# Attention, gated experts and channel mixing on one core: one block for the common steps and the last experts, global tokens loaded first, tokens split chunk by chunk

## The chip, the cores and the metric

The kernel runs on one core of one Trainium2 chip. Its time is the device time of one execution in microseconds; lower is better.

## The reference, cut to what matters

```python
def reference(...):
    # 1. attention: B=4, H=8, 512 local and 32 global tokens, head size 64
    out_g = sm(scale * q_g @ k_all.T) @ v_all            # 32 global queries see all 544 keys
    s_ll = where(|i - j| <= 32, scale * q_l @ k_l.T, -1e9)
    out_l = sm(concat(scale * q_l @ k_g.T, s_ll)) @ v_all
    x = concat(out_g, out_l)                             # (4, 544, 512)
    # 2. four experts of causal attention, head size 64, the top 2 of 4 per token
    logits = x @ w_gate;  w = softmax over the 2 largest
    for e in range(4):
        ye = sm(causal(scale * (x @ wq[e]) @ (x @ wk[e]).T)) @ (x @ wv[e]) @ wo[e]
        out += where(e chosen, w_e, 0) * ye
    # 3. channel mixing of x = out with the token before it
    xk, xr = mu_k * x + (1 - mu_k) * x_prev, mu_r * x + (1 - mu_r) * x_prev
    return sigmoid(xr @ w_r) * (relu(xk @ w_k) ** 2 @ w_v)
```

## The kernel before

Every fp32 product of the experts and of the mixing is made of three passes over operands that are split in two parts (high and low, `XH`/`XL` for the tokens): `three_passes`, lines 39 to 41. ACT makes the high part by a copy, and DVE or POOL the low part by a subtraction.

The program has three blocks. Each engine runs its own list of instructions in a block, in the order written, and all engines meet at its end.

**Block 1** (`attention_and_experts`, blocks from L1247) has 53 steps `t`. A unit of attention (12 per batch: four pairs of heads in two halves, and two units of global queries per half batch) is scored at step t, exponentiated at t+1, turned at t+2 (`LAG_TURN`), multiplied by V at t+3 and turned back into `xP` at t+4. Keys, queries and global tokens are themselves turned by TensorE in `turn(t)`, at the steps that `K_AT`, `Q_AT` and `G_AT` say; `G_AT = {3: 1, 9: 2}` puts the global tokens of a batch's second half at step 3 of 12, that is t = 15 for batch 1. From t = 17 on the steps are *common*: step t also does slot s = 0..11 of the experts of batch b, `b, s = divmod(t - 17, 12)`, for batches 0, 1 and 2. A batch's slots are: 0 and 3 queries, 1 and 4 keys, 2 values, from 3 on nine units of scores, and in 5 to 8 the output product of the batch before (`output`, kept in `xP` by ACT at L1049).

Before slot 0 of batch b (TensorE waits in `first`, L933) all 4 chunks of its tokens are split: ACT in `split_hi` (L638), DVE in `split_lo` (L737), at the steps that `x_split_at` gives: one chunk of 544 columns at t = 10, one at 11, two at 16, then each 12 steps later. The expert weights of batch 0 are split at t = 11 to 18, two pieces of 16 a step (`split_weights`, L644 on ACT, L378 on POOL): `WQ` at 11 and 12, `WK` at 13 and 14, `WV` at 15 and 16, `WO` at 17 and 18.

SyncE issues all loads in one order, `attention_sync`. A load waits only for the buffer that it fills: four buffers of pairs (`QKn`), two of global tokens (`Gn`), two of V (`VW`), and copies within `VW` that wait for their own loads (L336).

**Block 2** (`last_experts`, from L1388) is the 12 slots of batch 3 alone. Beside them the weights of the mixing are loaded (`raw_b`), split by ACT (L1447) and POOL (L1487), one piece a slot, and the first 256 tokens are mixed by DVE: `mix` is a difference of neighbours (`step`, L1355) and then four multiply-adds (L1358), for `mu_k` in slot 5 and for `mu_r` in slot 7. ACT and DVE split the mixed tokens in slots 6 to 9 (L1436, L1459). TensorE multiplies them by `w_k` (`hidden`, 12 products of 256 columns for each pair (g, k)) in slots 9 and 10 and between the last units, then does the last eight output products.

**Block 3** (`channel_mix_phase`, from L1529) has nine rounds of 256 tokens: `hidden` for g = 0..3, of which g = 0, 1 of the first round come from block 2; relu, square and split on ACT and DVE; the gate product; and the product with `w_v`, for which block 3's first round also splits `w_v`.

Of the kernel before, what the change touches and what calls it, by code (L numbers as in the profile page):

```python
# [19 lines left out]
ALU = mybir.AluOpType  # L20
ACT = mybir.ActivationFunctionType
AX = mybir.AxisListType
P = 128
# [233 lines left out]
def attention_sync(nc, sp, keep, a, e, ins):  # L257
# [51 lines left out]
    for b in range(1, B):  # L309
        load_global(b, 0)  # L310
        load_pair(4 * b)
        load_pair(4 * b + 1)
        if b == 1:
            load_v(b, 0)
            load_projection(0)
            load_projection(1)
            copy_v(sp, a, b, 0)
            load_values_and_outputs()
            load_pair(4 * b + 2)
        else:  # L320
            load_pair(4 * b + 2)
            load_v(b, 0)
            copy_v(sp, a, b, 0)
        load_global(b, 1)
# [235 lines left out]
def attention_scalar(nc, act, keep, a, e, banks):  # L560
# [90 lines left out]

def x_split_at(t):

    return {10: (0,), 11: (1,), 16: (2, 3)}.get((t - 10) % UNITS + 10, ()) if t >= 10 else ()


def attention_vector(nc, dve, keep, a, e, banks):
# [75 lines left out]
    def split_lo(t):  # L733
        for dc in x_split_at(t):
            b = (t - 10) // UNITS
            dve.wait_ge(keep.x_hi, DC * b + dc + 1)
            nc.vector.tensor_tensor(keep.XL[:, dc, 0:S], keep.xP[:, dc, 1 + S * b:1 + S * b + S], keep.XH[:, dc, 0:S],  # L737
                                    ALU.subtract).then_inc(keep.x_lo, 1)
# [40 lines left out]
def experts_tensor(nc, pe, keep, a, e):  # L779
# [153 lines left out]
    def first(b, s):  # L933
        if s == 0:
            pe.wait_ge(keep.x_lo, DC * b + DC)
# [306 lines left out]
def attention_and_experts(nc, keep, e, ins):  # L1242

    with ExitStack() as stack:
        a = attention_memory(keep, Memory(nc, stack))
        keep.attention = a
        with nc.Block() as block:  # L1247

            @block.sync
            def _(sp):  # L1250
                attention_sync(nc, sp, keep, a, e, ins)

            @block.gpsimd
            def _(pool):
                at, ex = attention_pool(nc, pool, keep, a, e), experts_pool(nc, pool, keep, e)
                at.keys_global(-1)
                at.keys_global(0)
                copy_v(pool, a, 0, 0)
                ex.set_up()
                for t in range(STEPS):  # L1260
                    if t:
                        at.keys_global(t)
                    if t == 4:
                        copy_v(pool, a, 0, 1)
                    if shared(t):
                        ex.scale(*slot_of(t))
                    at.split_weights(t)

            @block.tensor
            def _(pe):  # L1270
                at, ex = attention_tensor(nc, pe, keep, a, e), experts_tensor(nc, pe, keep, a, e)
                keep.banks = at
                pe.wait_ge(a.pool_set, IDENTITIES)
                pe.wait_ge(a.dve_set, 1)
                at.turn(-1)
                pe.wait_ge(a.dve_set, 3)
                for t in range(STEPS):
                    at.turn_probs(t)
                    if not shared(t):
                        at.weigh(t)  # L1280
                        at.scores(t)
                        at.turn(t)
                        at.turn_back(t)
                        continue
# [436 lines left out]
```

## Time and profile before

| | |
|---|---|
| median of 3 runs | 630.64 us (628.83 to 631.39) |
| the profiled execution | 631.75 us, of which the span is 630.0 |
| busy, share of the span | TensorE 90%, its weight loads 75%, DVE 51%, ACT 44%, POOL 17% |
| mean granted TensorE clock | 0.965 |
| block 1 | to 309 us |
| block 2 | 309 to 388 us |
| block 3 | 388 us to the end |

In the rows below PE is TensorE and PEld its weight loads, DVE VectorE, ACT ScalarE, POOL GpSimd and SPq SyncE's queue. In a timeline a row is a start, a length, an instruction or a run of like ones with what it writes and reads, and in brackets the idle time before it and what ended it. A granted clock of 1.00 is 2.4 GHz, 0.50 is 1.2 GHz; a stretch's figure is the mean of the two over it.

### The profile page before, as it was taken

The page shows a single profiled execution, that of the slowest core. Times are in us where ns is not written, and L with a number is a line of the kernel's source. Part 1 is how long each engine was busy: PE and PEld are TensorE (multiplying, and loading weights), DVE is VectorE, ACT ScalarE, POOL GpSimd, SP SyncE. Part 2 cuts the span into 40 slices and gives each one's busy share as a digit, 9 for nine tenths or more (in the row PEclk, how much of TensorE's full clock was granted, in tenths as well). Part 3 has the DMA queues.
Part 4 walks back from the last instruction along what each step waited for, and adds up shares of the span by engine and source line. Part 5 has one row for each costly group of instructions (what it writes and reads, how often), then busy time and mean ns, then how long its engine had stood idle before and what let it go on. Part 6 is the DMA issues. An engine that isn't in the chain of part 4 may idle for free. (4 is left out here: it accounts for less than half of the span.)

```text
span 630.0 us, 15122 instructions
## 1 busy us (share of the span) xinstructions
PE 569.9 (90%) x6100; PEld 475.1 (75%) x6100; DVE 321.6 (51%) x791; ACT 275.5 (44%) x721; POOL 105.4 (17%) x184
## 2 busy tenths in 40 slices
PE   4785799887999979999598898999999999999997
PEld 3564588555886858877496677798988989898986
DVE  4476335757366574564327543863735445363411
ACT  2477445665457573574335545522314131330401
POOL 4203221223003121032225461200000000000000
PEclk9699699999999999999799889999999999999999
DMA  6979653316124050000212310000000000000000
GB/s 156 181 174 228 149 116 91 68 34 159 35 54 105 6 118 2 3 2 2 68 34 69 95 72 1 1 35 17 18 34 1 34 0 34 18 18 33 1 34 17
DMA packets 75429, 36.53 MB, mean 58 GB/s; under 512 B 68320, under 2 KB 68320, under 8 KB 75360
## 3 DMA queue, kind: packets, MB, share of 16 engines
q1 hardware_dynamic: 74656, 33.23, 21.5%
q0 software_dynamic: 704, 2.33, 1.5%
q8 instruction: 49, 0.80, 0.5%
q14 instruction: 20, 0.16, 0.1%
HBM read 21.77 MB, written 4.46 MB: 42 GB/s over the span
## 5 line engine op out<-in xcount | busy, mean ns | idle before, releaser
L1588 ACT ACTIVATE square<-bank_S 128x512 f32<-128x512 f32 (+1 forms) x35 | 20.0, 573 | 140.9 <-PE bank_S L41 138.9
L39 PE MATMUL bank_S<-XH,w_kL 128*128 128x256 f32 (+1 forms) x280 | 78.7, 281 | 2.3 <-ACT square L1588 1.4
L40 PE MATMUL bank_S<-XL,w_kH 128*128 128x256 f32 (+1 forms) x280 | 78.4, 280 | 0.0
L41 PE MATMUL bank_S<-XH,w_kH 128*128 128x256 f32 (+1 forms) x280 | 78.4, 280 | 0.0
L39 PEld LDWEIGHTS bank_S<-XH,w_kL 128*128 128x128 f32 x280 | 52.9, 189 | 3.1 <-ACT square L1588 1.6
L39 PE MATMUL bank_W<-w_vH,HL 128*128 128x512 f32 x136 | 53.2, 391 | 0.7 <-DVE HL L1637 0.7
L40 PEld LDWEIGHTS bank_S<-XL,w_kH 128*128 128x128 f32 x280 | 52.9, 189 | 0.4
L40 PE MATMUL bank_W<-w_vL,HH 128*128 128x512 f32 x136 | 53.0, 390 | 0.0
L41 PE MATMUL bank_W<-w_vH,HH 128*128 128x512 f32 x136 | 53.0, 390 | 0.0
L41 PEld LDWEIGHTS bank_S<-XH,w_kH 128*128 128x128 f32 x280 | 52.9, 189 | 0.0
L1647 DVE TENSOR_TENSOR square<-square 128x512 f32<-128x512 f32 (+1 forms) x36 | 24.7, 689 | 42.5 <-ACT square L1588 42.3
L1234 POOL TENSOR_SCALAR scratch<-scratch,rinv_m,coef 128x128 f32<-128x128 f32 (+3 forms) x64 | 43.9, 695 | 0.0
L1664 DVE TENSOR_TENSOR gate<-bank_W,gate 128x512 f32<-128x512 f32 x17 | 11.8, 691 | 61.7 <-PE bank_W L41 61.7
L599 ACT ACTIVATE probs<-probs,nmax 128x128 f32<-128x128 f32 x128 | 40.5, 391 | 3.0 <-DVE nmax L700 3.0
L1029 ACT ACTIVATE scratch<-bank_S,nmax_m 128x128 f32<-128x128 f32 (+3 forms) x64 | 32.8, 518 | 16.1 <-DVE nmax_m L1169 16.0
L1226 POOL TENSOR_TENSOR waited<-rinv_m 128x2 f32<-128x2 f32 x36 | 7.0, 193 | 193.3 <-DVE rinv_m L1187 193.3
L1095 DVE COPY scratch<-bank_U 128x512 f32<-128x512 f32 (+3 forms) x36 | 18.4, 510 | 35.7 <-PE bank_U L896 33.5
L696 DVE TENSOR_TENSOR probs<-bank_U,mask 128x512 f32<-128x512 f32 x32 | 22.1, 689 | 27.6 <-PE bank_U L478 27.5
L1169 DVE TENSOR_REDUCE nmax_m<-bank_S 128x1 f32<-128x128 f32 (+3 forms) x64 | 28.4, 484 | 11.6 <-PE bank_S L869 11.3
L1358 DVE SCALAR_TENSOR_TENSOR mixed<-step,mu,xP 128x256 f32<-128x256 f32 (+1 forms) x72 | 30.9, 498 | 0.3
L1631 DVE TENSOR_TENSOR XL<-mixed,XH 128x1024 fp32r<-128x1024 f32 (+1 forms) x16 | 18.5, 1158 | 24.5 <-ACT XH L1608 23.0
L39 PEld LDWEIGHTS bank_W<-w_vH,HL 128*128 128x128 f32 x136 | 25.5, 188 | 6.6 <-DVE HL L1637 1.1
(250 smaller groups left out, 1451.8 us busy)
## 6 DMA issues: line engine op xcount, KB each, us to landing
out_dram<-gate SPq DMA_DIRECT2D x17, 256.0 KB, 2.0
QKn<-in_k_l_dram SPq DMA_DIRECT2D x32, 128.0 KB, 2.9
QKn<-in_q_l_dram SPq DMA_DIRECT2D x32, 128.0 KB, 3.0
VW<-in_v_l_dram SPq DMA_DIRECT2D x40, 96.0 KB, 2.2
VW<-VW SPq DMA_DIRECT2D x18, 130.0 KB, 3.6
raw_b<-in_moe_w_k_dram SPq DMA_DIRECT2D x8, 256.0 KB, 2.8
raw_v_c<-in_moe_w_v_dram SPq DMA_DIRECT2D x8, 256.0 KB, 5.0
VW<-VW SPq DMA_DIRECT2D x6, 325.0 KB, 3.6
```

What stands on the lines that cost most here:

```text
L39: nc.tensor.matmul(out, al, bh, start=(starts and k == 0), stop=False)
L40: nc.tensor.matmul(out, ah, bl, start=False, stop=False)
L41: last = nc.tensor.matmul(out, ah, bh, start=False, stop=(ends and k == n - 1))
L599: last = nc.scalar.activation(pr, pr, ACT.Exp, bias=a.nmax[:, place(n), at:at + 1])
L696: nc.vector.tensor_tensor(pr, ps_S[:, :, 0:2 * P].rearrange("p r (n k) -> p r n k", n=2), a.mask[:, 2 * half:2 * half + 2, :, :].rearrange ...
L1029: nc.scalar.activation(e.probs[:, slot, r, 0:n], ps_S[:, r, 0:n], ACT.Exp, bias=e.nmax[:, slot, r:r + 1], accum_out=e.den[:, slot, r:r + 1 ...
L1169: nc.vector.tensor_reduce(e.nmax[:, slot, r:r + 1], ps_S[:, r, 0:n], AX.X, ALU.max, negate=True).then_inc(e.maxed, 1)
L1234: last = nc.gpsimd.tensor_scalar(pr, pr, rinv[:, slot, r:r + 1], e.coef[:, i, 2 * ep + r:2 * ep + r + 1], ALU.mult, ALU.mult)
L1358: last = nc.vector.scalar_tensor_tensor(out=mixed[:, which, d, 0:n], in0=keep.step[:, d, 0:n], scalar=mu[:, which, d:d + 1], in1=xP[:, d, ...
L1588: nc.scalar.activation(square[:, g % 2, 0:2 * n], made, ACT.Relu).then_inc(relued, 1)
L1631: nc.vector.tensor_tensor(lo[:, :, 0:n], mixed[:, which, :, 0:n], hi[:, :, 0:n], ALU.subtract).then_inc((xk_lo, xr_lo)[which], 1)
L1647: nc.vector.tensor_tensor(square[:, g % 2, 0:2 * n], square[:, g % 2, 0:2 * n], square[:, g % 2, 0:2 * n], ALU.mult).then_inc(squared, 1)
```

## The change

Blocks 1 and 2 become one block: each engine runs straight from step 52 into slot 0 of batch 3. The memory of the attention is released before the block, and the buffers of the mixing lie over it; SyncE loads `mu` and `raw_b` once the last keys and queries are turned. In `attention_sync` both halves of `Gn` are asked for at the head of a batch, and batch 1's pair 6 ahead of the value and output weights. The tokens are split in five parts: the 512 local columns of chunks 0 to 3 at steps 10, 11, 12 and 14, and the 32 global columns of all four at step 16 (and each 12 later). At the last step DVE does its part ahead of the rest. The mixing on DVE is in slots 2 and 3 instead of 5 and 7, its splits in 5 and 6 (ACT) and 7 and 8 (DVE). `hidden` for g = 2 is in the first block, half of it ahead of the output products, half behind them.

```diff
@@ attention_sync
     for b in range(1, B):
         load_global(b, 0)
+        load_global(b, 1)
         load_pair(4 * b)
         load_pair(4 * b + 1)
         if b == 1:
...
             copy_v(sp, a, b, 0)
+            load_pair(4 * b + 2)
             load_values_and_outputs()
-            load_pair(4 * b + 2)
...
-        load_global(b, 1)
         load_pair(4 * b + 3)
@@ attention_scalar, split_hi
-        for dc in x_split_at(t):
-            b = (t - 10) // UNITS
-            act.wait_ge(a.x_kept, 10 * b + (5 if dc < 2 else 10))
-            if b:
-                act.wait_ge(e.qk_done, 8 * b)
-            nc.scalar.activation(keep.XH[:, dc, 0:S], keep.xP[:, dc, 1 + S * b:1 + S * b + S], ACT.Copy).then_inc(keep.x_hi, 1)
+        b, part = x_split_at(t)
+        if part is None:
+            return
+        chunks, cols = X_PARTS[part]
+        act.wait_ge(a.x_kept, 10 * b + X_KEPT[part])
+        if b:
+            act.wait_ge(e.qk_done, 8 * b)
+        nc.scalar.activation(keep.XH[:, chunks, cols], keep.xP[:, chunks, 1 + S * b:1 + S * b + S][:, :, cols], ACT.Copy).then_inc(keep.x_hi, 1)
...
+X_PARTS = [(slice(c, c + 1), slice(SG, S)) for c in range(DC)] + [(slice(0, DC), slice(0, SG))]
+X_KEPT = (2, 4, 7, 9, 10)
 def x_split_at(t):
-    return {10: (0,), 11: (1,), 16: (2, 3)}.get((t - 10) % UNITS + 10, ()) if t >= 10 else ()
+    if t < 10:
+        return 0, None
+    b, at = divmod(t - 10, UNITS)
+    return b, {0: 0, 1: 1, 2: 2, 4: 3, 6: 4}.get(at)
@@ the first block and last_experts become one block; of the latter:
-    MIX_AT, HIGH_AT, LOW_AT = (5, 7), (6, 8), (7, 9)
-    EARLY = (9, 10)
+    MIX_AT, HIGH_AT, LOW_AT, EARLY = (2, 3), (5, 6), (7, 8), (9, 10)
@@ sync, behind attention_sync
+            sp.wait_ge(a.k_turned, 4 * B)
+            sp.wait_ge(a.q_turned, 4 * B)
             with nc.allow_non_contiguous_dma(...):
                 sp.dma_start(keep.mu[:, 0, :], mu_k.rearrange("(c p) -> p c", p=P)).then_inc(mu_loaded, 16)
...
@@ tensor
             hidden(nc, keep, 1, 1, FIRST)
             ex.weigh(B, 1)
+            hidden(nc, keep, 2, 0, FIRST)
             for n in range(8):
                 ex.output(B, n)
-                if n == 1:
-                    pe.wait_ge(w_lo, len(pieces))
+            hidden(nc, keep, 2, 1, FIRST)
+            pe.wait_ge(w_lo, len(pieces))
@@ vector, common steps
                 ex.gate_ranks(b, s)
                 ex.maxima(b, s)
+                if t == last_step:
+                    at.split_lo(t)
                 at.norm(t)
...
                 ex.keep_probs(b, s)
-                at.split_lo(t)
+                if t != last_step:
+                    at.split_lo(t)
@@ vector, last experts
                 if s in MIX_AT:
                     if s == MIX_AT[0]:
                         dve.wait_ge(mu_loaded, 32)
-                        dve.wait_ge(e.o_kept, 8)
@@ channel_mix_phase, tensor
-                    for g in range(0 if c else 2, FC // 2):
-                        if c or g >= 2:
+                    for g in range(0 if c else 3, FC // 2):
+                        if c or g >= 3:
                             pe.wait_ge(relued, 4 * c + g - 1)
```

How the order of instructions moves, at three places. First SyncE's queue in the loads of batch 1, behind the copies of V's first half (`scratch` holds the raw expert weights). Before:

```order
L336 DMA VW<-VW 64x1040
L296 DMA scratch<-in_moe_wv_dram 128x4x64 x4
L297 DMA scratch<-in_moe_w_gate_dram 128x4x4
L299 DMA scratch<-in_moe_wo_dram 128x512 x2
L274 DMA QKn<-in_k_l_dram 128x4x64 x2
L274 DMA QKn<-in_q_l_dram 128x4x64 x2
L267 DMA Gn<-in_q_g_dram 32x4x64
L267 DMA Gn<-in_k_g_dram 32x4x64
L274 DMA QKn<-in_k_l_dram 128x4x64 x2
```

Now:

```order
L336 DMA VW<-VW 64x1040
L274 DMA QKn<-in_k_l_dram 128x4x64 x2
L274 DMA QKn<-in_q_l_dram 128x4x64 x2
L296 DMA scratch<-in_moe_wv_dram 128x4x64 x4
L297 DMA scratch<-in_moe_w_gate_dram 128x4x4
L299 DMA scratch<-in_moe_wo_dram 128x512 x2
L274 DMA QKn<-in_k_l_dram 128x4x64 x2
```

The pair of `Gn` has moved to the head of the batch's loads, and pair 6 ahead of the weights.

Second, DVE at the end of block 1 (slot 11 of batch 2) and the beginning of the last experts. Before:

```order
L1169 TENSOR_REDUCE nmax_m<-bank_S 128x1 x2
L1185 TENSOR_SCALAR den_m<-den_m 128x2
L1187 RECIPROCAL rinv_m<-den_m 128x2
L1095 COPY scratch<-bank_U 128x384
L737 TENSOR_TENSOR XL<-xP,XH 128x544 x2
L1247 UNCONDITIONAL_BRANCH
L1453 UNCONDITIONAL_BRANCH
L1095 COPY scratch<-bank_U 128x512
L1104 COPY KTm<-bank_W 128x272 x2
L1197 TENSOR_TENSOR YL<-bank_Y,YH 128x512
L1118 TENSOR_TENSOR g_gt<-scratch 128x80
```

Now:

```order
L1180 TENSOR_REDUCE nmax_m<-bank_S 128x1 x2
L748 TENSOR_TENSOR XL<-xP,XH 128x4x32
L1196 TENSOR_SCALAR den_m<-den_m 128x2
L1198 RECIPROCAL rinv_m<-den_m 128x2
L1106 COPY scratch<-bank_U 128x384
L1106 COPY scratch<-bank_U 128x512
L1115 COPY KTm<-bank_W 128x272 x2
L1208 TENSOR_TENSOR YL<-bank_Y,YH 128x512
L1258 TENSOR_TENSOR step<-xP 128x1024
L1261 SCALAR_TENSOR_TENSOR mixed<-step,mu,xP 128x256 x4
L1129 TENSOR_TENSOR g_gt<-scratch 128x80
```

The last split has 4 x 32 columns instead of 2 x 544 and stands right behind the maxima; the branches are gone; the first mixing stands ahead of the gate.

Third, DVE from slot 3's inverse on. Before:

```order
L1187 RECIPROCAL rinv_m<-den_m 128x2
L1169 TENSOR_REDUCE nmax_m<-bank_S 128x1 x2
L1104 COPY KTm<-bank_W 128x272
L1185 TENSOR_SCALAR den_m<-den_m 128x2
L1187 RECIPROCAL rinv_m<-den_m 128x2
```

Now:

```order
L1198 RECIPROCAL rinv_m<-den_m 128x2
L1261 SCALAR_TENSOR_TENSOR mixed<-step,mu,xP 128x256 x4
L1180 TENSOR_REDUCE nmax_m<-bank_S 128x1 x2
L1115 COPY KTm<-bank_W 128x272
L1196 TENSOR_SCALAR den_m<-den_m 128x2
L1198 RECIPROCAL rinv_m<-den_m 128x2
```

The second mixing stands ahead of slot 4's maxima, the copy of the keys and slot 4's inverse.

## Rows read from the trace of the kernel before

**Rows 1.** Waits of TensorE, us in total, times, longest.
```profile
PE bank_S L421 <- DMA Gn<-in_k_g_dram: 9.1, 2, 5.7
...
PE bank_W L39 <- PEq L1247: 5.5, 1, 5.5
...
PE bank_W L39 <- DVE XL L737: 2.8, 3, 0.9
```

**Rows 2.** Timeline of SyncE's queue before 65 us: start, length, engine, line, operation.
```profile
56.92 0.60 SPq L297 DMA_DIRECT2D scratch<-in_moe_w_gate_dram  x1
...
58.59 0.98 SPq L274 DMA_DIRECT2D QKn<-in_k_l_dram  x2
...
63.14 0.98 SPq L274 DMA_DIRECT2D QKn<-in_k_l_dram  x2
```

**Rows 3.** Timeline, TensorE and ACT, steps 15 to 17.
```profile
66.00 1.06 PE L500 MATMUL bank_A<-ident,probs 128*128 128x128 f32 x4
...
66.88 0.73 ACT L644 ACTIVATE WVH<-scratch 128x260 fp32r<-128x260 f32 x2
...
69.22 1.27 ACT L599 ACTIVATE probs<-probs,nmax 128x128 f32<-128x128 f32 x4
...
74.89 0.60 PE L39 MATMUL bank_W<-XH,WQL 128*128 128x272 f32 x1 [0.90 <-DVE XL L737]
```

**Rows 4.** DMA issues: count, size, us from issue to landing.
```profile
scratch<-in_moe_w_gate_dram SPq DMA_DIRECT2D x1, 8.0 KB, 3.4
```

**Rows 5.** Timeline at the end of the first block.
```profile
302.76 1.29 DVE L1169 TENSOR_REDUCE nmax_m<-bank_S 128x1 f32<-128x512 f32 x2 [0.71 <-PE bank_S L869]
...
305.65 2.53 POOL L1234 TENSOR_SCALAR scratch<-scratch,rinv_m,coef 128x512 f32<-128x512 f32 x2
...
309.69 0.57 PE L39 MATMUL bank_W<-XH,WQL 128*128 128x272 f32 x1 [5.48 <-PEq L1247]
```

**Rows 6.** Busy time by stretch, PEclk the granted clock.
```profile
309.69:314.00 4.31, 4.31 (x25) 3.88 (x25) 0.00 (x0) 0.40 (x1) 0.00 (x0) 0.53 0.79 227
...
346.00:350.00 4.00, 3.50 (x11) 0.99 (x11) 0.81 (x3) 2.86 (x7) 2.75 (x4) 0.73 0.00 0
...
362.00:370.00 8.00, 8.00 (x55) 6.36 (x56) 3.51 (x8) 3.29 (x11) 4.20 (x5) 0.60 0.41 153
...
390.00:394.00 4.00, 4.00 (x37) 4.00 (x36) 3.56 (x5) 3.66 (x7) 2.68 (x2) 1.00 0.00 0
```

**Rows 7.** Timeline of batch 3's experts, slots 3 to 9.
```profile
328.50 0.24 DVE L1118 TENSOR_TENSOR g_gt<-scratch 128x80 bf16<-128x80 f32 x1 [3.14 <-ACT scratch L1004]
...
340.04 1.24 DVE L1355 TENSOR_TENSOR step<-xP 128x1024 f32<-128x1024 f32 x1
...
341.31 2.99 DVE L1358 SCALAR_TENSOR_TENSOR mixed<-step,mu,xP 128x256 f32<-128x256 f32 x4
...
346.50 0.19 PE L853 MATMUL bank_S<-causal,identb 128*128 128x32 bf16 x1 [2.53 <-ACT scratch L1029]
...
354.91 2.68 DVE L1358 SCALAR_TENSOR_TENSOR mixed<-step,mu,xP 128x256 f32<-128x256 f32 x4
...
359.89 0.29 PE L866 MATMUL bank_S<-causal,identb 128*128 128x128 bf16 x2 [1.62 <-ACT scratch L1029]
```

**Rows 8.** Timeline around the second block boundary.
```profile
381.66 0.39 PE L39 MATMUL bank_W<-YH,WOL 128*128 128x272 f32 x1 [1.42 <-DVE YL L1197]
...
388.06 0.40 ACT L1049 ACTIVATE xP<-bank_W 128x272 f32<-128x272 f32 x1 [0.36 <-PE bank_W L41]
...
388.74 0.60 ACT L1588 ACTIVATE square<-bank_A 128x512 f32<-128x512 f32 x1 [0.28 <-PEq L1388]
...
389.39 0.39 PE L39 MATMUL bank_S<-XH,w_kL 128*128 128x256 f32 x1 [1.37 <-ACT square L1588]
...
401.59 0.50 PE L39 MATMUL bank_W<-w_vH,HL 128*128 128x512 f32 x1 [0.66 <-DVE HL L1637]
```

**Rows 9.** Timeline of DVE, end of slot 11 of the first common batch.
```profile
153.60 1.76 DVE L737 TENSOR_TENSOR XL<-xP,XH 128x544 fp32r<-128x544 f32 x2
```

More of the change, by code:

```diff
@@ L733, in split_lo @@
     def split_lo(t):
[L734 to L738, printed above, removed]
+        b, part = x_split_at(t)
+        if part is None:
+            return
+        chunks, cols = X_PARTS[part]
+        dve.wait_ge(keep.x_hi, len(X_PARTS) * b + part + 1)
+        nc.vector.tensor_tensor(keep.XL[:, chunks, cols], keep.xP[:, chunks, 1 + S * b:1 + S * b + S][:, :, cols],
+                                keep.XH[:, chunks, cols], ALU.subtract).then_inc(keep.x_lo, 1)
     def set_up(first):
@@ L934, in first @@
         if s == 0:
[L935 removed]
+            pe.wait_ge(keep.x_lo, len(X_PARTS) * (b + 1))
         if not b and s < 3:
@@ L1239, in experts_pool @@
     return steps
[L1242 to L1284, printed above, removed]
-                    b, s = slot_of(t)
-                    ex.scores(b, s)
-                    at.weigh(t)
-                    ex.first(b, s)
-                    at.turn(t)
-                    ex.weigh(b, s)
-                    at.scores(t)
-                    at.turn_back(t)
-                    ex.second(b, s)
-                    ex.turn_probs(b, s, t)
-            @block.scalar
-            def _(act):
-                at, ex = attention_scalar(nc, act, keep, a, e, keep.banks), experts_scalar(nc, act, keep, a, e)
-                act.wait_ge(a.dve_set, 2)
-                at.keep_turned(-1)
-                for t in range(STEPS):
-                    at.keep_probs(t)
-                    at.split_hi(t)
-                    if not shared(t):
-                        at.exps(t)
-                        at.keep_turned(t)
-                        at.keep_out(t)
-                        if t == LAG_TURN:
-                            act.wait_ge(a.dve_set, 4)
-                    else:
-                        b, s = slot_of(t)
-                        at.exps(t)
-                        ex.exps(b, s)
-                        ex.keep_first(b, s)
-                        at.keep_turned(t)
-                        ex.y_high(b, s)
-                        at.keep_out(t)
-                        ex.keep_second(b, s)
-                        ex.keep_probs(b, s)
-                    at.split_weights(t)
-            @block.vector
-            def _(dve):
-                at, ex = attention_vector(nc, dve, keep, a, e, keep.banks), experts_vector(nc, dve, keep, a, e)
-                at.set_up(True)
-                at.keep_keys(-1)
-                at.set_up(False)
-                for t in range(STEPS):
-                    if not shared(t):
-                        at.norm(t)
-                        at.maxima(t)
-                        at.keep_keys(t)
-                        at.split_lo(t)
-                        continue
-                    b, s = slot_of(t)
-                    ex.gate_ranks(b, s)
-                    ex.maxima(b, s)
-                    at.norm(t)
-                    ex.gate_shares(b, s)
-                    ex.keep_keys(b, s, 0)
-                    at.keep_keys(t)
-                    at.maxima(t)
-                    ex.invert(b, s)
-                    ex.y_low(b, s)
-                    ex.keep_keys(b, s, 1)
-                    ex.keep_probs(b, s)
-                    at.split_lo(t)
@@ L1367, in mix, with attention_and_experts @@
     last.then_inc(done, 1)
-def last_experts(nc, keep, e, mu_k, mu_r, w_k, w_r, w_v):
-    a, last = keep.attention, B - 1
+def attention_and_experts(nc, keep, a, e, ins, mu_k, mu_r, w_k, w_r, w_v):
+    last, last_step = B - 1, STEPS - 1
     pieces = [(w_k[P * c:P * c + P, n:n + 512], keep.w_kH[:, c, n:n + 512], keep.w_kL[:, c, n:n + 512])
```

273 lines of the change are left out of this document (176 added, 97 removed).

## The prediction

> **What bounds the kernel now.** I read the waits of TensorE first, because the kernel's last chain is TensorE alone for its whole second half. TensorE's two largest single waits are for a load and for a block boundary: 5.7 us for the global keys `Gn`, and 5.5 us at L1247, the end of the first block [rows 1]. A third row there, 2.8 us in three waits of at most 0.9, is for the split tokens `XL`, once per batch before its experts start. Then I read, stretch by stretch, what stands around each wait, and the granted clock behind it.
>
> *Front.* SyncE issues loads back to back until 65 us. The transposes of step 15 wait until 65 us for `Gn` of batch 1's second half, which is issued last but for pair 7 [rows 1, 2]. The first expert product starts at 74.89 us [rows 3].
>
> *First boundary.* TensorE's next work starts at 309.69 us, after 5.48 us of idle, so its last ended at 304.2. Between them POOL scales until 305.65 + 2.53 = 308.18, and the barrier follows [rows 5]. The stretch behind it has a granted clock of 0.53: TensorE is nearly all the time at its lower level, 1.2 GHz [rows 6].
>
> *Last experts.* DVE's mixing stands in slots 5 and 7. TensorE then waits 2.53 us at L853 and 1.62 us at L866 for exponentials whose maxima came late [rows 7]. Behind these waits the granted clock is 0.73 for 4 us and 0.60 for 8 [rows 6].
>
> *Tail.* TensorE waits 1.42 us for `YL`. The next block starts on ACT at 388.74 us, and the value products start at 401.59, on the heels of DVE and ACT: 12.85 us that TensorE does not set [rows 8].
>
> **The change, part by part.** The sum is made against the profiled execution, 631.75 us (a span of 630.0); the median of the three runs is 630.64. The same differences are taken off the median.
>
> 1. *Load order.* `Gn` moves ahead of pair 4, pair 6 ahead of the value weights. In the old order pair 6 and `Gn` occupied SyncE from 58.59 to 63.14 us, 4.55 us [rows 2]; this now stands before the value weights. SyncE has no wait to lose there, so all before that load shifts and pair 7 behind it keeps its place. The `Gn` wait of 5.7 us goes [rows 1]. What is late next is the value weights: the gate weights, last of that group, are issued at 56.92 + 4.55 = 61.5 us, and such a load lands 3.4 us after issue [rows 2, 4], so at 64.9 us. ACT reached them at 66.88 us before, without waiting for them. ACT is in order, so behind them stand 0.73 (the two pieces), a copy of probabilities (0.60, as the activation of 512 columns in [rows 8]), the small token split (0.3) and the exponentials (1.27) [rows 3]: 67.8 us. TensorE then turns (1.06 us at the low clock [rows 3]; I count the products with V behind it alike) and starts the experts at 69.9 us instead of 74.89: **-5.0 us**. Ends: -3.5 and -6.5, with the weights 1.5 us later or earlier. The loads between (pairs 4 and 5, V, `WQ`, `WK`) are later by `Gn`'s part alone, about 1.5 us; at most that delays steps 11 to 15, and ACT would then wait for the value weights that much less. In later batches `Gn`'s second half is also asked for a pair earlier; its slot has been read a batch before, so SyncE gains no wait that a load needs.
>
> 2. *Token split by chunk.* Before, two chunks of 544 columns came last in each batch: 1.76 us on DVE at 153.60 [rows 9]. Now 4 x 32 columns come last. Of the `XL` waits the two at batches 1 and 2 go (the one at batch 0 is in point 1): -1.8 us. In exchange chunks 2 and 3 are subtracted in slots 7 and 9 of the three common batches: six pieces of 0.88 us. In slot 9 DVE had idle time; in slot 7 it had little. Ends: 0 and 6 x 0.88 = 5.3 us; I take 0.8 us, near the lower, since DVE's work in slot 9 is not followed by a wait of TensorE. **-1.0 us**.
>
> 3. *First boundary gone.* TensorE's next work needs only the last split. It stands on DVE behind the maxima that end at 302.76 + 1.29 = 304.05 us, plus 0.3: 304.35 us instead of 309.69, -5.3 us. The clock need not fall: 4.31 us at 0.53 is 2.0 us lost [rows 6]. **-7.3 us**. Work that the barrier hid (POOL's scaling) now lies beside 24 products of slot 0 and is done before it is wanted. The loads of `mu` and of the first raw weights, which came at 309.5 us, now stand behind the last attention transposes, where SyncE has nothing else to issue: nothing gained, since ACT converts them in the same slots as before.
>
> 4. *Mixing moved to slots 2 and 3.* Gone: 2.53 + 1.62 us of waits, and 3.50 x 0.27 + 8.00 x 0.40 = 4.1 us of low clock [rows 6], -8.3 us in all. Added in slot 2: 1.24 + 2.99 = 4.23 us of DVE where it was idle 3.14 us before the gate [rows 7], so the gate is 1.1 us late. Added in slot 3: 2.68 us [rows 7] ahead of slot 4's maxima, and queued behind them the copy of the keys and the inverse that POOL wants. No row shows these two places. Ends: nothing, if it is all covered, and the full 1.1 + 2.7 us. The nearest rows are the same work in slots 5 and 7, where 4.23 us on DVE cost TensorE 2.53 (six tenths): I take 0.6 + 1.6 = 2.2 us. Behind that wait the clock: nothing (the wait of 1.37 us at 389.39 was followed by a clock of 1.00 [rows 6, 8]) up to 3.2 us (8.00 x 0.40, behind the 1.62 us wait [rows 6, 7]); the middle, 1.6 us. **-4.5 us**. ACT's conversions in slots 5 and 6 and DVE's subtractions in 7 and 8 cost nothing beside it: their cover is the products of a slot; without it 1.2 us each.
>
> 5. *Third pair of hidden products before the second boundary.* TensorE runs 37 products in 4 us there, so 12 take 1.3 us [rows 6]. The first 12 fill the 1.42 us wait for `YL`: free. The next 12 come after the outputs, and the boundary waits for them. Before, it waited 0.40 us for ACT's last output copy [rows 8], which these now cover; so the block starts 0.9 us later. Its 12.85 us chain to the values is ACT's and DVE's, and keeps its length: +0.9 us. TensorE, with 2.6 us less to do in it, now stands idle some 3 us before the values. The clock behind that: ends 0 and 2.0 us (the stretch at 309.69 us); I take 1.0. **+1.9 us**.
>
> Here a rule speaks against the change. A row first: behind 5.48 us of idle the granted clock was 0.53, behind 2.53 us 0.73, behind 1.37 us 1.00 [rows 5 to 8]. The Trainium skill (TensorE: Matmul & The Clock Gate, the HAM clock gate) says that the low rate is the default and that only activity lifts it, so idle time ahead of dense products costs twice. By that rule, points 4 and 5 would take the upper of their clock terms; the trace agrees for two of these waits and not for the third.
>
> Sum: -5.0 - 1.0 - 7.3 - 4.5 + 1.9 = -15.9 us. From the median that is 614.7 us (from the profiled execution 615.9).
>
> **The rivals.**
> - *The value weights are the wait (17%).* Point 1 gives 2 us, not 5, because the 16 DMA engines are nearly full there and the late group lands at 68 us. For: SyncE issues without a pause and pair 6 takes 3 us [rows 2]. Against: total bytes until then are the same. 614.7 + 3 = 618 us.
> - *The mixing's wait only moves (12%).* In slots 2 and 3 it stands ahead of the gate and of the first maxima, the part of the batch with the longest chain on DVE; TensorE waits 4 us there, and the clock falls behind it. Point 4 gives 0.5 us: 619 us. Against: TensorE has its longest projections in these slots.
> - *Both new idle stretches start a stretch at the low clock (10%).* The upper ends of both clock terms, 1.6 + 1.0 us more: 617.3 us. The Trainium skill's clock rule (same page and section as above) would make it so.
> - *Slower than before (3%).* Each of the six new token pieces in slots 7 and 9 stops TensorE by its full 0.88 us and is followed by a low stretch worth 2.0 us, as at 309.69: 6 x 2.88 = 17.3 us in place of 0.8, so 631 us; with the tail at its upper end too, 633 us. It decides from 2.8 us apiece. Against it: DVE idles in slot 9, and it was 1.76 us in one place before, for a wait of 0.9.
> - *The change moves work but not the end (3%)*: the first three together, some +8 us, and the boundary's time taken up by another wait; 628 to 633 us.
> - The forecast itself: 55%, 611 to 619 us.
>
> **How the numbers follow.** Upper ends of the gains (-6.5, -1.8, -7.5, -6.1, +0.9) give -21 us, 609.6. The rivals at 617 to 619 with 1.5 us of spread each end near 621. Range 609.5 to 621.5 us; outside it are the last two cases and the tails of the others. 0.5% is 3.2 us, about what a measurement of this kernel tells from no change. Faster by more: all cases but the last two, 0.94; within: 0.03; slower: 0.03.
>
> **What would show each step.** Right: no `Gn` wait of TensorE; ACT waiting for the value weights until about 65 us; the first expert product near 70 us; no gap near 304 us less those 6 us, and a clock of 1.0 behind it; L853's and L866's successors without a wait in the last slots and a shorter one in slot 4 or 5; the value products of the last block about 12.9 us after its start, with TensorE idle 3 us before them. Wrong: a wait on the token split in slots 8 or 10 of the common batches, ACT waiting for weights past 67 us, or a low clock in stretches that ran at 1.00 before.

## The result, and the profile after

| | before | changed |
|---|---|---|
| median, first comparison | 631.01 us | 609.48 us (609.32 to 611.60, 4 runs) |
| ratio, 95% interval | | 0.9673 [0.964, 0.9705] |
| second comparison | 630.45 us | 613.01 us (608.91 to 616.32, 6 runs), 0.972 [0.9683, 0.9757] |
| profiled execution, its span | 631.75, 630.0 | 609.34, 607.6 |
| TensorE busy, mean granted clock | 90%, 0.965 | 92%, 0.986 |

The median of the ten runs of the changed kernel is 610.6 us. It is faster by some 20 us, where 15.9 were forecast: the first median lies 0.02 us below the lower end of the range, the median of all ten inside it, and both lie below the 611 to 619 us of the forecast itself. Below, the two profiled executions are compared: their spans differ by 22.4 us.

The changed kernel's waits of TensorE (us in total, times, longest). The `Gn` wait of 5.7 us [rows 1] is gone; what is left under that name is the first one, in the front. The boundary row and the `XL` row have no successor. The wait for `HL`, the values of the first mixing round, has grown from 0.66 us [rows 8] to 3.0.

```profile
PE bank_S L421 <- DMA Gn<-in_k_g_dram: 3.3, 1, 3.3
...
PE bank_W L39 <- DVE HL L1620: 3.0, 1, 3.0
...
PE bank_A L500 <- ACT xP L629: 2.3, 1, 2.3
...
PE bank_S L877 <- ACT scratch L1040: 1.3, 2, 0.9
```

**Front.** Timelines of ACT and of TensorE in the changed kernel, steps 15 to 17, against [rows 3].

```profile
64.31 0.73 ACT L646 ACTIVATE WVH<-scratch 128x260 fp32r<-128x260 f32 x2 [1.29 <-DMA scratch<-in_moe_w_gate_dram]
65.06 0.60 ACT L610 ACTIVATE PTs<-bank_A 128x512 f32<-128x512 f32 x1
65.56 0.30 ACT L640 ACTIVATE XH<-xP 128x128 fp32r<-128x128 f32 x1
65.76 1.26 ACT L599 ACTIVATE probs<-probs,nmax 128x128 f32<-128x128 f32 x4
```

```profile
67.55 0.63 PE L500 MATMUL bank_A<-ident,probs 128*128 128x128 f32 x4 [2.29 <-ACT xP L629]
...
68.70 0.39 PE L39 MATMUL bank_W<-XH,WQL 128*128 128x272 f32 x1
```

The chain is the one forecast: ACT waits for the value weights until 64.31 us (64.9 forecast), turns to the rest in the order counted, and the first expert product starts at 68.70 us (69.9 forecast, 74.89 before).

**End of the common steps.** The first product of batch 3 follows TensorE's last work of the common steps at once, and the clock stays up; [rows 5, 6] showed 5.48 us of idle and a clock of 0.53.

```profile
295.11 0.87 PE L907 MATMUL bank_U<-ident,scratch 128*128 128x128 f32 x6
296.07 0.39 PE L39 MATMUL bank_W<-XH,WQL 128*128 128x272 f32 x1
```

```profile
294.00:298.00 4.00, 3.87 (x34) 2.83 (x32) 2.29 (x6) 1.97 (x7) 1.81 (x4) 1.00 0.01 4
298.00:302.00 4.00, 4.00 (x40) 3.83 (x37) 0.69 (x1) 1.80 (x6) 0.95 (x2) 1.00 0.00 0
```

**Mixing.** DVE's timeline in slots 2 and 3, then TensorE's only two waits above 0.2 us from 318 to 360 us.

```profile
309.89 1.22 DVE L1258 TENSOR_TENSOR step<-xP 128x1024 f32<-128x1024 f32 x1
311.15 1.67 DVE L1261 SCALAR_TENSOR_TENSOR mixed<-step,mu,xP 128x256 f32<-128x256 f32 x4
313.12 0.24 DVE L1129 TENSOR_TENSOR g_gt<-scratch 128x80 bf16<-128x80 f32 x1 [0.30 <-ACT scratch L1015]
...
317.98 1.65 DVE L1261 SCALAR_TENSOR_TENSOR mixed<-step,mu,xP 128x256 f32<-128x256 f32 x4
```

```profile
321.14 0.28 PE L877 MATMUL bank_S<-causal,identb 128*128 128x128 bf16 x2 [0.42 <-ACT scratch L1040]
350.60 0.39 PE L39 MATMUL bank_S<-XH,w_kL 128*128 128x256 f32 x1 [0.94 <-ACT scratch L1040]
```

The same four multiply-adds took 2.99 and 2.68 us in slots 5 and 7 [rows 7]. They now take 1.67 and 1.65. In slot 2 the mixing fits into DVE's idle time: 1.22 + 1.67 = 2.89 us against 3.14 [rows 7], and the gate still finds DVE idle for 0.30 us. TensorE's wait behind the mixing of slot 3 is 0.42 us; for both slots 2.2 were forecast. GpSimd is idle beside the mixing of slot 2, but not beside that of slot 3:

```profile
318.48 1.75 POOL L1245 TENSOR_SCALAR scratch<-scratch,rinv_m,coef 128x128 f32<-128x128 f32 x2
```

The same scaling took 0.87 us in the kernel before. So in slot 3 it is GpSimd that pays, and DVE keeps its 1.65 us. No stretch of 4 us between 294 and 378 us has a clock below 1.00.

**Tail.** TensorE around the second boundary, and its stretches (the first figure after the length is TensorE's busy time, the third from the end the granted clock).

```profile
367.13 0.39 PE L39 MATMUL bank_S<-XH,w_kL 128*128 128x256 f32 x1 [1.44 <-ACT square L1571]
378.79 0.50 PE L39 MATMUL bank_W<-w_vH,HL 128*128 128x512 f32 x1 [3.03 <-DVE HL L1620]
```

```profile
374.00:378.00 4.00, 1.76 (x8) 1.11 (x6) 3.70 (x5) 3.12 (x6) 1.42 (x1) 1.00 0.00 0
378.00:382.00 4.00, 3.21 (x10) 2.56 (x11) 3.96 (x9) 0.39 (x1) 0.00 (x0) 0.73 0.02 4
382.00:386.00 4.00, 4.00 (x17) 3.20 (x16) 2.30 (x4) 3.97 (x5) 0.00 (x0) 0.84 0.00 0
```

The 3.03 us wait is the forecast 3 us. The values come 12.80 us after the last block's start on ACT (365.99 us), where 12.85 were forecast. The clock falls behind the wait: 4 x 0.27 + 4 x 0.16 = 1.7 us.

The sum by sections, from the starts of the same instructions in both traces:

| section | before, us | after, us | difference | forecast |
|---|---|---|---|---|
| start to the first expert product | 74.89 | 68.70 | -6.2 | -5.0 |
| the first two common batches | 162.62 | 160.46 | -2.2 | -1.0 (batches 1 and 2) |
| third common batch, boundary | 72.18 | 66.91 | -5.3 | -5.3 |
| batch 3's slots to the first `WO` product of the last outputs | 71.97 | 61.90 | -10.1 | -2.0 and -4.5 |
| from there to the first product with `w_v` | 19.93 | 20.82 | +0.9 | +0.9 |
| from there to the second round | 11.02 | 12.65 | +1.6 | +1.0 |
| the rest | 217.39 | 216.16 | -1.2 | 0 |

### The profile page after: what moved, and what is told of

Same layout as the page of the kernel before. It is cut to its first block and busy times, and to the rows that moved or that the text cites. A ratio compares the mean times of both kernels' runs of the same rounds, so it can differ in the third digit from the quotient of the medians.

```text
span 607.6 us, 15122 instructions
## 1 busy us (share of the span) xinstructions
PE 560.3 (92%) x6100; PEld 468.2 (77%) x6100; DVE 316.8 (52%) x795; ACT 276.7 (46%) x725; POOL 105.2 (17%) x184
## 5 line engine op out<-in xcount | busy, mean ns | idle before, releaser
L1245 POOL TENSOR_SCALAR scratch<-scratch,rinv_m,coef 128x128 f32<-128x128 f32 (+3 forms) x64 | 42.2, 669 | 0.0
L41 PEld LDWEIGHTS bank_W<-w_vH,HH 128*128 128x128 f32 x136 | 25.9, 190 | 5.5
```

The costliest lines, as they stand in the source:

```text
L41: last = nc.tensor.matmul(out, ah, bh, start=False, stop=(ends and k == n - 1))
L1245: last = nc.gpsimd.tensor_scalar(pr, pr, rinv[:, slot, r:r + 1], e.coef[:, i, 2 * ep + r:2 * ep + r + 1], ALU.mult, ALU.mult)
```

## The experiments

Medians are of 4 to 6 runs; one kernel's runs spread over 2 to 8 us, so a difference in time below some 3 us isn't read from them, but from the traces. The ratios are to the kernel before, measured beside each; where a text says "later" or "longer" it compares with the changed kernel.

**Load order undone** (`u_loads`). In the changed kernel, `load_global(b, 1)` goes back ahead of pair 4b + 3, and pair 6 behind the weights.

```diff
-        load_global(b, 1)            # behind load_global(b, 0)
+        load_global(b, 1)            # ahead of load_pair(4 * b + 3)
-            load_pair(4 * b + 2)
             load_values_and_outputs()
+            load_pair(4 * b + 2)
```

> The changed kernel with the old order of loads alone (Gn of the second half behind pair 6, value and output weights ahead of it). Theory (the front's gain is the load order): TensorE waits about 5.7 us for Gn again and the first expert product starts near 74 us instead of 68.70; 5 to 7 us slower than the changed kernel (about 615.5 us). Rival (the small split at step 16 made the front's gain, since it shortened what stands behind the last copy): first product by 70.5 us, at most 2 us slower.

618.2 us, 0.9795 [0.9748, 0.9843]. The `Gn` wait is back, 6.0 us in total, and the first product starts at 77.64 us.

**The two halves of the new load order.** One kernel (`f_gn`) has only `Gn` back behind the weights, the other (`f_values`) only pair 6.

```diff
# f_gn
-        load_global(b, 1)            # behind load_global(b, 0)
+        load_global(b, 1)            # ahead of load_pair(4 * b + 3)
# f_values
-            load_pair(4 * b + 2)
             load_values_and_outputs()
+            load_pair(4 * b + 2)
```

> The changed kernel with Gn's second half back behind pair 6 and the weights, but pair 6 still ahead of the weights. Theory (Gn itself is the stop, the order of pair 6 and the weights matters little): TensorE waits 5 to 6 us for Gn again and the first expert product is 4 to 8 us late, the whole loss of the run with the old order. Rival (pair 6 ahead of the weights is what helps): under 2 us slower.

614.9 us, 0.9757 [0.9729, 0.9786]; a `Gn` wait of 5.0 us, first product at 75.45.

> The changed kernel with the value, gate and output weights of the experts loaded ahead of pair 6 again, while the global keys stay first. In the changed kernel ACT waits 1.29 us for the value weights, until 64.3 us, and the first expert product starts at 68.70 us (68.1 to 73.1 over its runs and near variants). Theory (after the change the value weights are late only slightly, pair 6 does not matter): the value weights' wait on ACT goes, pair 6 comes 3 to 4 us later and is wanted by the steps just before, so the first product starts between 1 us earlier and 3 us later; time 608 to 615. Rival (the value weights are what sets the start): first product 1.3 to 2 us earlier, time 607.5 to 611.

608.73 us (608.26 to 615.08), 0.9662 [0.9596, 0.9729]. ACT's wait for the value weights is gone: it splits them at 64.56 us, straight behind its other work, against 64.31 in the changed kernel. First product at 72.91 us, in an execution whose clock was 0.50 from 56 to 64 us. So `Gn` carries the gain, and pair 6 is neutral within the spread. Whether the wait of 1.29 us for the value weights delays the start of the changed kernel is not shown: here ACT's work ahead of them ended 1.5 us later than there (64.55 against 63.02 us), so it could not gain by their coming earlier.

**Token split undone** (`u_split`): the old parts, two chunks last. DVE's early place at the last step stays.

```diff
-X_PARTS = [(slice(c, c + 1), slice(SG, S)) for c in range(DC)] + [(slice(0, DC), slice(0, SG))]
+X_PARTS = [(slice(0, 1), slice(0, S)), (slice(1, 2), slice(0, S)), (slice(2, 4), slice(0, S))]
-X_KEPT = (2, 4, 7, 9, 10)
+X_KEPT = (5, 5, 10)
-    return b, {0: 0, 1: 1, 2: 2, 4: 3, 6: 4}.get(at)
+    return b, {0: 0, 1: 1, 6: 2}.get(at)
```

> The changed kernel with the old token split (chunks 0 and 1 whole at steps 10 and 11, chunks 2 and 3 at step 16; DVE still splits ahead at the last step). Theory (the late big split stops TensorE at each of the four batch starts, 0.9 us or more each, and once starts a low-clock stretch of 1 to 2 us): 3 to 6 us slower than the changed kernel. Rival (as in the prediction: of 1.8 us gained, 0.8 is paid for the pieces in slots 7 and 9): 1 us slower, 2.5 with the last step.

614.77 us (609.03 to 617.4), 0.974 [0.969, 0.9791], not separable from the changed kernel's ten runs. The `XL` waits are back (2.0 us in three). From the first expert product to batch 3's first it takes 227.4 us, as the changed kernel does (227.4): the waits return, and an equal time elsewhere goes. By the trace this part is worth nothing that can be seen, at most the 1 us that was forecast.

**Two blocks again** (`u_block`), with all else as changed: the boundary stands before batch 3's slots, and the loads of `mu` and `raw_b` behind it.

```diff
+    with nc.Block() as block:        # a block of its own for the loops over SLOTS of batch 3
             for s in range(SLOTS):
                 ex.scores(last, s)
```

> The changed kernel with the common steps and the last experts in two blocks again, all else as changed. Theory (the barrier waits for POOL's scaling, about 1.5 to 2.5 us that start some 1 us after TensorE's end, plus over 1 us of the block's own): TensorE idles 3 to 5.5 us between the blocks and starts the next at a low clock; 5 to 8 us slower than the changed kernel. Rival (with the small split at the end the barrier is nearly free, since 5.5 us was mostly the two large subtractions): under 3 us slower.

614.18 us, 0.9754 [0.9723, 0.9786]. TensorE idles 4.47 us at the boundary, and the stretch behind it has half the clock:

```profile
299.57 0.56 PE L39 MATMUL bank_W<-XH,WQL 128*128 128x272 f32 x1 [4.47 <-PEq L1286]
```

```profile
299.00:303.00 4.00, 3.43 (x16) 3.21 (x18) 0.00 (x0) 0.34 (x1) 0.00 (x0) 0.50 0.43 98
303.00:307.00 4.00, 4.00 (x36) 3.67 (x33) 0.19 (x1) 1.02 (x5) 0.00 (x0) 0.84 0.53 170
```

Batch 3's first product comes 4.1 us later after the first expert product, and the slots take 47.8 us instead of 45.7: 6.2 us for the block. The median is only 3.6 us above that of the changed kernel's ten runs; in this profiled execution the clock stayed up behind the wait for the values, which gives 1.6 us back.

**The block alone** (`only_block`): the changed kernel with the other four parts undone, by the diffs of `u_loads`, `u_split` and `u_tail` and this line (DVE's early split at the last step stays).

```diff
-MIX_AT, HIGH_AT, LOW_AT, EARLY = (2, 3), (5, 6), (7, 8), (9, 10)
+MIX_AT, HIGH_AT, LOW_AT, EARLY = (5, 7), (6, 8), (7, 9), (9, 10)
```

> The kernel before with only its first two blocks merged into one, and the memory laid out as in the changed kernel: load order, token split, mixing slots and the third pair of hidden products are as before. Theory: the boundary's 5.48 us of idle and the low clock behind it go, -7.3 us, and the seven later rounds each take 27.69 us instead of 27.87 (-1.2 us) since that comes with the merge's memory layout: 631 - 8.5 = 622.5, range 620.5 to 624.5. Rival A (the rounds' 0.17 us come from one of the other four parts): rounds of 27.87 us, time 623.5 or more. Rival B (the parts overlap, and the merge alone gives less because the later waits absorb it): over 625.

622.38 us (620.13 to 623.98), 0.9857 [0.9793, 0.9921], as the theory had it. The rounds of block 3 take 27.69 us, not 27.87. From batch 3's first product to the first `WO` product it takes 67.5 us, 4.5 less than in the kernel before, of which the clock behind the boundary is 2.0. TensorE's waits behind the mixing are as long as before (2.54 and 1.62 us), but behind the second the clock stayed at 1.00, where the kernel before ran at 0.60 for 8 us [rows 6]. So some 2.5 us of this run's gain are not the block's.

**Mixing back** in slots 5 and 7 (`u_mix`): the line just shown, alone, in the changed kernel.

> The changed kernel with the mixing on DVE back in slots 5 and 7, its splits in 6, 8 and 7, 9. Theory (slots 2 and 3 are free on DVE, slots 5 and 7 are not, and each wait there starts a low-clock stretch): waits of about 2.5 and 1.6 us at the scores of slots 7 and 9 return, granted clock under 0.8 behind them; 6 to 9 us slower than the changed kernel. Rival (the wait would have moved but for the block boundary, whose removal let the engines run ahead): no wait above 1 us there, under 3 us slower.

617.92 us, 0.98 [0.9749, 0.9851]. From batch 3's first product to the first hidden product it takes 52.5 us instead of 45.7. DVE, GpSimd and TensorE in this kernel, and the clock behind the first wait:

```profile
327.44 2.99 DVE L1261 SCALAR_TENSOR_TENSOR mixed<-step,mu,xP 128x256 f32<-128x256 f32 x4
342.49 2.68 DVE L1261 SCALAR_TENSOR_TENSOR mixed<-step,mu,xP 128x256 f32<-128x256 f32 x4
```

```profile
325.67 2.27 POOL L1245 TENSOR_SCALAR scratch<-scratch,rinv_m,coef 128x384 f32<-128x384 f32 x2
327.91 1.44 POOL L1322 TENSOR_TENSOR w_kL<-raw_b,w_kH 128x512 fp32r<-128x512 f32 x1
```

```profile
332.62 0.19 PE L864 MATMUL bank_S<-causal,identb 128*128 128x32 bf16 x1 [2.52 <-ACT scratch L1040]
347.46 0.29 PE L877 MATMUL bank_S<-causal,identb 128*128 128x128 bf16 x2 [1.62 <-ACT scratch L1040]
```

```profile
334.00:338.00 4.00, 4.00 (x15) 2.04 (x15) 0.95 (x3) 1.41 (x3) 2.00 (x2) 0.50 0.04 15
338.00:342.00 4.00, 4.00 (x31) 3.56 (x31) 0.44 (x3) 1.42 (x7) 0.97 (x2) 0.68 0.13 51
...
350.00:354.00 4.00, 4.00 (x34) 3.13 (x34) 2.98 (x8) 1.85 (x7) 2.77 (x4) 1.00 0.66 247
```

Both waits are back at their old length, and so is the length of the multiply-adds. The low clock is back only behind the first wait, 4 x 0.50 + 4 x 0.32 = 3.3 us; behind the second it stayed at 1.00. To the first `WO` product the section takes 68.8 us instead of 61.9: 6.9 us. The two waits less the 0.42 us, and the 3.3 us, make 7.0.

GpSimd is busy beside the multiply-adds here, and was idle beside the first four in the changed kernel. One by one, six of the eight take 0.47 to 0.77 us. The other two, one in slot 5 and one in slot 7, began while a subtraction of GpSimd was under way; each takes 1.50 us and ends 0.28 us behind that subtraction. That of slot 5, against the row of `w_kL` above (327.91 to 329.35 us):

```profile
328.13 1.50 DVE L1261 SCALAR_TENSOR_TENSOR mixed<-step,mu,xP 128x256 f32<-128x256 f32 x1
```

GpSimd's scaling in slot 5 (2.27 us instead of 1.31) lies almost whole beside `step` (326.16 to 327.40 us), which pays nothing: 1.24 us against 1.22. The next kernel puts only GpSimd's work to the test.

**GpSimd made busy** (`x_pool`) beside the first mixing of the changed kernel.

```diff
                 ex.scale(last, s)
+                if s == 2:
+                    pool.wait_ge(keep.stepped, 1)
+                    for c in range(2):
+                        nc.gpsimd.tensor_tensor(keep.WRL[:, c, :], keep.xP[:, c, 1:1 + D], keep.xP[:, c, 0:D], ALU.subtract)
```

> The changed kernel, in which GpSimd gets two extra subtractions of 512 columns (input columns of the tokens, written to a place that its own later work overwrites) beside the first four mixing instructions of slot 2, where it stood idle. In the kernel before, these four instructions took 2.99 us in slot 5, while GpSimd scaled 128x384 probabilities in 2.27 us; in the changed kernel they take 1.67 us in slot 2 with GpSimd idle, and the same scaling takes 1.31 us. Theory (the mixing became cheaper by its new place because GpSimd is idle there, and that is why the term for the mixing was too small): the four instructions take 2.3 to 3.0 us and GpSimd's two subtractions more than their usual 1.28 us each; the second four in slot 3 stay at 1.65. The end moves by 0 to +1.3 us, so the time is 609 to 614 as the changed kernel's runs. Rival (the length came from something else in slot 5, such as what TensorE or ACT did there): the four instructions stay at 1.67 us and GpSimd's at 1.28.

612.05 us (611.03 to 614.84), 0.9699 [0.9646, 0.9751].

```profile
314.13 4.37 DVE L1261 SCALAR_TENSOR_TENSOR mixed<-step,mu,xP 128x256 f32<-128x256 f32 x4
...
322.26 1.66 DVE L1261 SCALAR_TENSOR_TENSOR mixed<-step,mu,xP 128x256 f32<-128x256 f32 x4
```

```profile
314.17 2.21 POOL L1323 TENSOR_TENSOR w_rL<-xP 128x512 fp32r<-128x512 f32 x2 [6.21 <-DVE step L1258]
316.67 1.55 POOL L1326 TENSOR_TENSOR w_kL<-raw_b,w_kH 128x512 fp32r<-128x512 f32 x1 [0.28 <-ACT w_kH L1418]
```

```profile
320.56 0.28 PE L877 MATMUL bank_S<-causal,identb 128*128 128x128 bf16 x2 [1.18 <-ACT scratch L1040]
```

The four multiply-adds take 4.37 us instead of 1.67, more than the 2.3 to 3.0 expected, as a third subtraction, the usual one, came to lie beside them too: three of the four take 1.25 to 1.51 us, the one without a subtraction 0.47. The two extra subtractions take no longer than elsewhere (2.21 against twice 1.28), so that half of the expectation missed; only the third does (1.55). The second four, in slot 3, stay at 1.66, as expected. TensorE waits 1.18 us in slot 4, where it did not wait, and the slots take 1.3 us longer: half of DVE's 2.7. No stretch of 4 us in the slots has a clock below 1.00.

The Trainium skill (SBUF — State Buffer, Who interferes with whom) says that a DVE instruction with two inputs in SBUF contends with a GpSimd instruction that reads SBUF, for a port that one of them holds for a whole instruction. The multiply-add reads `step` and `xP`; that DVE slows from 1.67 to 4.37 us agrees, and so does the single one of 1.50 us that ends behind the subtraction. Which of the two engines pays is not the same everywhere: in slot 3 of the changed kernel it was GpSimd.

**Third pair of hidden products.** One kernel (`u_tail`) has both halves back in the last block, the other (`t_half`) only the second half, k = 1.

```diff
# u_tail; t_half takes out the second line only (in both, the last block's loop does what was taken out)
-            hidden(nc, keep, 2, 0, FIRST)
-            hidden(nc, keep, 2, 1, FIRST)
```

> The changed kernel with the third pair of hidden products back in the last block. Theory (the last block's first 12.85 us are set by ACT and DVE; products moved ahead of it start it later and leave TensorE idle 3 us before the values, with a low clock behind): the last block starts 0.9 us earlier, the wait before the values is 0.7 instead of 3.03 us, the clock stays at 1.00; 2 to 2.6 us faster than the changed kernel, about 607.2 us. Rival (the products fill the 1.42 us wait for YL, a gain): 1 to 1.5 us slower.

608.59 us (607.79 to 611.88), 0.9654 [0.9605, 0.9703]. From the fourth group of hidden products to the second round it takes 34.9 us instead of 37.6.

> The changed kernel with only the first half of the third hidden pair in the first block (it fills the wait for YL); the second half is back in the last block. Theory (the second half alone delays the last block's chain and makes the idle time before the values): the last block starts 0.9 us earlier, the wait before the values falls from 3.0 to under 2.1 us and no low clock follows; 0.9 to 2.6 us faster than the changed kernel, as the run with both halves back. Rival (any work taken out of the last block's start lengthens the idle time and drops the clock): under 0.5 us faster.

610.37 us, 0.9698 [0.9667, 0.9729]. The same section takes 36.5 us: the first product with `w_v` comes 1.0 us earlier, as expected, but TensorE still waits 2.75 us ahead of it, where less than 2.1 was expected, and the clock falls behind that as in the changed kernel.

**The changed kernel once more** (`after_again`).

> The changed kernel once more, on the same chip as the others of this call, as the base for them. Both theories: about 609.5 us, within 2 us.

613.01 us, 608.91 to 616.32, the slower ones at a lower mean clock (0.972 at 616.32, 0.989 at 608.91). The expectation of 609.5 within 2 us missed. The profiled one, 613.98, had its first product at 73.12 us.

**Two parts undone together** (`tail_values`): the third pair back in the last block, pair 6 behind the weights.

> The changed kernel with two of its parts undone at once: the third pair of hidden products is back in the last block, and the value, gate and output weights of the experts are loaded ahead of pair 6 (the global keys stay first). The changed kernel ran at 608.9 to 616.3 over ten runs, with the third pair undone at 607.8 to 611.9, and with pair 6 behind the weights at 608.3 to 615.1. Theory (the third pair costs a low stretch and 0.9 us in the tail, worth 1 to 2.6 us; pair 6 is neutral): the section from the fourth group of hidden products to the second round takes 34.9 us as with the third pair undone alone, instead of 37.6, and the median is 607.5 to 611. Rival (the low clock behind the wait for the values is chance, not the third pair): a section of 36.5 us or more and a median like the changed kernel's, 611 to 613.

606.51 us (604.64 to 611.76), 0.965 [0.9604, 0.9696]: the lowest median of all, as far as intervals that overlap with the changed kernel's can tell. The section to the second round takes 35.0 us. Its profiled execution shows where a part of the spread lies. These are two stretches of the front, the only two in which the clocks differ, in this kernel and then in the changed kernel's second profile.

```profile
16.00:32.00 16.00, 13.29 (x203) 9.44 (x204) 7.31 (x21) 8.42 (x23) 4.24 (x8) 1.00 1.05 199
...
56.00:72.00 16.00, 11.73 (x228) 9.18 (x210) 8.52 (x24) 12.08 (x38) 5.53 (x9) 1.00 0.78 183
```

```profile
16.00:32.00 16.00, 10.78 (x194) 7.24 (x192) 6.58 (x18) 7.50 (x22) 4.23 (x8) 0.68 1.06 194
...
56.00:72.00 16.00, 10.70 (x210) 7.48 (x208) 8.55 (x22) 10.11 (x32) 6.23 (x9) 0.75 0.83 193
```

With the full clock its first expert product starts at 66.56 us, with the low stretches the changed kernel's at 73.12. The two differ in the place of pair 6 as well, which was neutral above. The clock is not all: the changed kernel's first profile, at 0.79 and 0.82 in these stretches, starts at 68.70 us. Why a front runs at the one clock or the other stays open.

## Why the prediction was right, and where not

1. *Load order.* The mechanism came as forecast: the `Gn` wait went, the value weights came late next, landed at 64.3 us (64.9), and did not set more than 1.3 us. The term was -5.0 and measured -6.2. TensorE's turning and the products with V ran at the full clock, 0.63 us where 1.06 was counted, and ACT's copies overlapped a little. In ten profiled executions with `Gn` first the first product came at 66.6 to 73.1 us (mean 69.7), in four with `Gn` late at 74.9 to 77.6 (mean 76.2). The rival of the late value weights (17%) is out.
2. *Token split.* Forecast -1.0, measured 0 to -1: the three `XL` waits went, but `u_split`, in which they are back, loses no time to its batch 3. In the profile the first common batches gave 2.2 us; 4 x 0.30 + 4 x 0.13 = 1.7 us of it is a low stretch of the kernel before. It is not this part's: `only_block`, with the old split, takes 160.6 us for these two batches, as the changed kernel does (160.5).

```profile
138.00:142.00 4.00, 2.96 (x24) 1.66 (x28) 2.69 (x8) 2.94 (x10) 1.26 (x3) 0.70 0.47 106
142.00:146.00 4.00, 3.14 (x79) 2.31 (x72) 3.01 (x8) 2.21 (x9) 0.00 (x0) 0.87 0.47 100
```

   The rival of stops in slots 7 and 9 (3%) found no wait to stand on.
3. *First boundary.* -5.3 of idle as forecast, and the 2.0 us of clock too; undone alone it costs 6.2 us in the trace, with the small split in place.
4. *Mixing.* This is the step that was mis-sized: -4.5 forecast, -8.1 measured in the two profiles (the -10.1 of the section without the boundary's 2.0), and 6.9 us when it is undone alone. What goes was about right in the profiles, 8.3 us. Its waits came back in full when the slots were put back; its low clock came back as 3.3 us, and behind the second wait, where the forecast counted 3.2 us, not at all, there and in `only_block`. So about 1 us of the -8.1 is a clock that the kernel before need not have had. What is added was wrong: 2.2 us of waits and 1.6 of clock were counted, 0.42 and 0 came. Three readings belong to this:
   - The forecast carried DVE's 4.23 and 2.68 us over from slots 5 and 7, as if they belonged to the work. They belonged to GpSimd's subtractions beside it, one in each slot, which each hold up one multiply-add by 1.0 us; slots 2 and 3 have none beside the mixing, and it takes 2.89 and 1.65 us. The 2.89 us fit into the 3.14 us of idle, so the 0.6 counted for slot 2 did not come.
   - In slot 3 a scaling of GpSimd does lie beside it, and there GpSimd paid (1.75 us instead of 0.87).
   - In slot 3 the six tenths of DVE's time that reach TensorE were too much as well: 0.42 of 1.65 us is a quarter. In slot 2 it was a half of what was added in `x_pool`.

   The 12% rival, a wait that only moves, is out, and so is the low clock behind it.
5. *Tail.* +0.9 to the values as forecast; the clock behind the 3 us wait cost 1.6 us where 1.0 was taken between 0 and 2.0. Of the 10% rival, that both new idle stretches are followed by a low clock, one half came. The rule of the Trainium skill that the prediction set against the change (TensorE: Matmul & The Clock Gate, the HAM clock gate) was borne out here in seven of nine profiled executions, and not in point 4, where there was hardly any idle for it to act on. Undoing the third pair gives 2.6 us of the section back, 1.0 of it in any execution and 1.6 where the clock fell, so this part of the change does harm; the medians (608.6 against 610.6 us) go the same way, within their spread.
6. *The rest.* -1.2 us had no term: seven rounds of 27.69 us instead of 27.87. They come with the block alone, and stay when the two blocks are set apart again in the changed kernel's memory, so they follow neither the barrier nor any of the other parts. The new places of the buffers are the likeliest of what is left; they were not tried by themselves, and of the kernel before only one execution was profiled.

Together: -1.2 (1), -1.2 (2, by chance), -3.6 (4), +0.6 (5) and -1.2 (6) make the 6.5 us between forecast and profile. The biggest miss, point 4, is beyond the -6.1 that its end had in the range. Point 4 itself had named an end of no cost at all, -8.3; the range kept the 2.2 us of waits in its end. With points 1 and 6 this is why the result lies at the range's lower end. Some 2 of the 6.5 us, the 1.2 of point 2 and the 1 of point 4, are luck: a low clock in the one profile of the kernel before that no part of the change accounts for.

## What to carry to other kernels

When a step is moved, take its duration from its inputs and its shape, not from the slot where it stood: look for a second row of the same form, and at what GpSimd does beside each, instruction by instruction. A wait that one engine causes and the low clock behind it often go together, so moving DVE work of 4.5 us into its idle time gave 7 to 8 us. And filling a short wait ahead of a boundary with work taken from behind it can open a longer wait there: count both, with the clock behind the second.

## What the runs showed of the hardware

- Four DVE multiply-adds of 128x256 (two inputs in SBUF) take 1.67 us beside an idle GpSimd, 2.68 us beside one subtraction, 2.99 beside one and the end of a scaling, and 4.37 beside three subtractions. Singly, it is 0.48 us for one alone and 1.25 to 1.51 for one beside a subtraction.
- Beside a scaling of GpSimd in slot 3 the same four take 1.65 us, and the scaling 1.75 instead of 0.87.
- The same wait of 3.00 to 3.04 us ahead of the first product with `w_v` was followed by a low stretch in seven of nine profiled executions (12.6 us or more to the second round) and by the full clock in two (11.01 us); behind a wait of 0.66 to 0.76 us in that place it was full in all four. Behind a wait of 1.62 us in the slots it was low in one of three, behind 2.52 to 2.54 us in all three.
- The clock in the first 72 us differs between executions of one program: 0.79 and 0.82 in two stretches of 16 us in one profile of the changed kernel, 0.68 and 0.75 in the other, with the first expert product at 68.70 and 73.12 us.
- Rounds that issue the same products differ by 0.6%: 27.87 us in the one profile of the kernel before, 27.69 in all thirteen others, the same to 0.01 us in every round. The cause is open; the buffers lie elsewhere.
